# Token mixing written transposed, the channel stage without turns of u, and its convolution accumulated in PSUM

**Trace summary.** The page is one execution under the profiler, slowest core; times in us unless marked ns, Lnnn a source line. Parts: engine busy times, 40 slices in busy tenths (PEclk is TensorE's granted clock), DMA queues, the critical chain, the costliest instruction groups (busy, mean ns, idle before and its releaser), DMA issues. The chain is left out here.

```text
span 732.1 us, 13828 instructions
## 1 busy us (share of the span) xinstructions
PE 679.0 (93%) x3904; PEld 591.6 (81%) x3904; DVE 408.9 (56%) x988; ACT 294.4 (40%) x767; POOL 257.8 (35%) x331
## 2 busy tenths in 40 slices
PE   3999999999459999999999999977499999999997
PEld 2888888888447888888888888857499999999995
DVE  2677677677245545735556465531935744753770
ACT  3666666666233323323233223414334334425331
POOL 3645445446012212122121212303763364255222
PEclk9999999999779999999999999997789999999999
DMA  5555745655401001510330061153102202200111
GB/s 181 163 171 172 224 153 190 217 157 178 140 21 29 21 10 42 187 29 0 127 116 14 0 194 50 54 176 146 42 1 88 83 18 72 86 29 14 44 43 44
DMA packets 43841, 68.25 MB, mean 93 GB/s; under 512 B 3744, under 2 KB 20128, under 8 KB 43680
## 3 DMA queue, kind: packets, MB, share of 16 engines
q1 hardware_dynamic: 43808, 67.85, 28.6%
HBM read 48.97 MB, written 18.87 MB: 93 GB/s over the span
## 5 line engine op out<-in xcount | busy, mean ns | idle before, releaser
L852 POOL TENSOR_TENSOR z_lo<-z_raw,z_hi 128x512 fp32r<-128x512 f32 x48 | 61.4, 1300 | 213.2 <-ACT z_hi L886 213.2
L277 ACT ACTIVATE probs<-masked,neg_max 128x260 f32<-128x260 f32 (+1 forms) x192 | 92.7, 484 | 59.2 <-DVE neg_max L326 59.0
L1015 PE MATMUL acc<-z_hi,w2h 128*128 128x512 f32 x288 | 114.3, 397 | 0.0
L1015 PE MATMUL acc<-z_hi,w2l 128*128 128x512 f32 x288 | 112.3, 390 | 0.0
L1015 PE MATMUL acc<-z_lo,w2h 128*128 128x512 f32 x288 | 112.3, 390 | 0.0
L326 DVE CUSTOM_DVE_ANT_0 masked<-ps_s,mask 128x260 f32<-128x260 f32 (+1 forms) x192 | 69.4, 403 | 54.7 <-PE ps_s L401 51.3
L1292 DVE SCALAR_TENSOR_TENSOR taps<-m_raw,conv_w,taps 128x384 f32<-128x384 f32 x128 | 76.2, 668 | 0.0
L918 DVE TENSOR_TENSOR xT_lo<-ps_x,xT_hi 128x512 fp32r<-128x512 f32 x24 | 16.6, 691 | 98.9 <-ACT xT_hi L873 98.9
L1183 POOL TENSOR_TENSOR g_lo<-g_raw,g_hi 128x384 fp32r<-128x384 f32 x32 | 32.4, 1013 | 101.8 <-ACT g_hi L1230 101.7
L443 PE MATMUL ps_o<-v_sb,probsT 128*128 128x64 f32 x384 | 66.5, 268 | 0.0
L401 PE MATMUL ps_s<-k_sb,q_sb 64*128 64x260 f32 (+1 forms) x384 | 53.4, 398 | 11.5 <-POOL mask L214 11.5
(11 more groups left out here) (94 smaller groups left out, 1517.1 us busy)
## 6 DMA issues: line engine op xcount, KB each, us to landing
k_sb<-kT SPq DMA_DIRECT2D x16, 396.0 KB, 5.5
q_sb<-qT SPq DMA_DIRECT2D x16, 384.0 KB, 5.1
v_sb<-vP SPq DMA_DIRECT2D x16, 384.0 KB, 3.4
x_scratch<-x_sb SPq DMA_DIRECT2D x16, 384.0 KB, 4.4
x_nat<-x_scratch SPq DMA_DIRECT2D x24, 256.0 KB, 3.3
x_res<-x_scratch SPq DMA_DIRECT2D x24, 256.0 KB, 3.9
u_scratch<-u_sb SPq DMA_DIRECT2D x24, 256.0 KB, 2.9
u_nat<-u_scratch SPq DMA_DIRECT2D x8, 768.0 KB, 4.6
```

What stands on the lines that cost most here:

```text
L277: nc.scalar.activation(probs[e][:, i, lo:hi], masked[2 * t + e][:, lo:hi], ACT.Exp, bias=neg_max[:, s, e, i:i + 1], scale=-1.0, accum_out= ...
L852: nc.gpsimd.tensor_tensor(z_lo[s % ZR][:, part, :], z_raw[:, part, :], z_hi[s % ZR][:, part, :].bitcast(F32), ALU.subtract).then_inc(z_lo_ ...
L1015: last = nc.tensor.matmul(acc[t][:], l, r, start=s == 0 and m == 0 and a == 0, stop=s == T - 1 and m == 1 and a == 2)
```

**Timings so far.**

| what | value |
|---|---|
| time, median of 3 runs | 731.56 us (731.41 to 732.04) |
| profiled execution, time and span | 733.87 us, 732.1 us |
| TensorE matmul busy | 679.0 us (93%) |
| VectorE, ScalarE, GpSimd busy | 408.9, 294.4, 257.8 us |
| mean granted TensorE clock | 0.967 of full speed |
| TensorE waits from 480 us on | 9.2 us for g_raw, 4.4 us at the start of the last stage, 2.6 us for m_lo, 2.3 us for uT_lo, 2.3 us before the last outputs |
| VectorE, one relu and sum (one input in PSUM, output in SBUF) | 558 ns |
| VectorE, one convolution tap (all in SBUF) | 668 ns |
| granted clock at 490 to 505 us, 515 to 520, 525 to 535 | 0.53 to 0.57, 0.71, 0.50 |

**Reference program.**

```
# B, S, D = 4, 768, 512; x is the attention output, (B, S, D)
theta = x @ w_theta
zr, zi = x * np.cos(theta), x * np.sin(theta)
y = einsum('ts,bsd->btd', w_tok_r, zr) + einsum('ts,bsd->btd', w_tok_i, zi)
u = x + y
m = u + np.maximum(u @ w_ch, 0.0)

mp = concatenate([zeros((B, 4, D)), m], axis=1)       # causal, 5 taps
gate_pre = sum(conv_w[k] * mp[:, k:k + S, :] for k in range(5))
gate = 1 / (1 + np.exp(-gate_pre))
out = (gate * (m @ w_val)) @ w_out
```

**Modification.**

`mix_tokens` now makes the matmuls with z as the weights and the token matrix as the moving operand, so that the banks hold channels by tokens: four banks of 128 channels by 512 tokens, and two banks that each hold two blocks of 128 channels by 256 tokens. The residual x is then needed transposed: ScalarE copies each turned tile of x once more, it is stored to a DRAM scratch, and read back by banks. u goes to DRAM transposed, and `mix_channels` loads it so, with no turns and no copies of them out of PSUM. The PSUM banks of that stage are given out anew: channels and values share two, and four hold the convolution, whose taps now accumulate in PSUM and are issued between the relu sums. The gates come in two pairs between the copies of the outputs, and GpSimd makes the remainder of m before that of u.

```diff
+        xT_raw = [sb(f"xT_raw{r}", [P, CB, P]) for r in range(XR)]
...
-            def load_res(b, t, first=False):
-                if not first:
-                    sp.wait_ge(u_done, T * (b + 1) + t - RR + 1)
+            def bank_of(scr, b, j):
+
+                if j < CB:
+                    return scr[bass.ds(b, 1), j * P:(j + 1) * P, 0:C].rearrange("o p t -> (o p) t")
+                k = 2 * (j - CB)
+                return scr[bass.ds(b, 1), k * P:(k + 2) * P, C:S].rearrange("o (k p) t -> p (o k) t", p=P)
+
+            def two_halves(tile, j):
+                return tile[:] if j < CB else tile[:].rearrange("p (k t) -> p k t", k=2)
+
+            def load_res(b, j):
+
+                if j < RR:
+                    for t in range(T):
+                        sp.wait_ge(xT_out[t], 16 * (b + 1))
+                        sp.sem_inc(sp_gate2, 1)
+                sp.wait_ge(u_done, T * (b + 1) + j - RR + 1)
                 sp.sem_inc(sp_gate2, 1)
-                sp.dma_start(x_res[t % RR][:], x_scr[bass.ds(b, 1), t * P:(t + 1) * P, :]
-                             .rearrange("o p c -> (o p) c")).then_inc(res_in[t % RR], 16)
-
-            for t in range(RR):
-                load_res(0, t, first=True)
+                sp.dma_start(two_halves(x_res[j % RR], j), bank_of(xT_scr, b, j)).then_inc(res_in[j % RR], 16)
+
+            def store_xT(b, s):
+                sp.wait_ge(xT_raw_done, T * b + s + 1)
+                sp.sem_inc(sp_gate2, 1)
+                sp.dma_start(xT_scr[bass.ds(b, 1), :, s * P:(s + 1) * P].rearrange("o (k p) t -> p (o k) t", p=P),
+                             xT_raw[s % XR][:]).then_inc(xT_out[s], 16)
 
...
                     if s > 0 and not last:
                         load_x(b + 1, s - 1)
+                    if s < T - 3:
+                        store_xT(b, s + 3)
+                    elif not last:
+                        store_xT(b + 1, s + 3 - T)
+                    if s == T - 2:
+                        for j in range(RR):
+                            load_res(b, j)
...
-                    sp.dma_start(u_nat0[:], u_scr[0, 0:T // 2 * P, :]
-                                 .rearrange("(t p) c -> p t c", p=P)).then_inc(u_in0, 16)
...
+                    sp.dma_start(uT0[:], uT_scr[0, :, 0:S // 2].rearrange("(k p) t -> p k t", p=P)).then_inc(u_in0, 16)
+                for j in range(T):
+                    sp.wait_ge(u_done, T * (b + 1) + j + 1)
                     sp.sem_inc(sp_gate2, 1)
-                    sp.dma_start(u_scr[bass.ds(b, 1), t * P:(t + 1) * P, :].rearrange("o p c -> (o p) c"),
-                                 u_sb[t % RR][:]).then_inc(u_out[t % RR], 16)
-                    if t < T - RR:
-                        load_res(b, t + RR)
-                    elif not last:
-                        load_res(b + 1, t + RR - T)
+                    sp.dma_start(bank_of(uT_scr, b, j), two_halves(u_sb[j % RR], j)).then_inc(u_out[j % RR], 16)
+                    if j < T - RR:
+                        load_res(b, j + RR)
...
+            for t in range(3):
+                store_xT(0, t)
...
             def xT(b, s):
                 n = T * b + s
                 act.wait_ge(turned2, n + 1)
+                wait_count(act, xT_out[(s - XR) % T], 16 * (b + 1) if s >= XR else 16 * b)
+                nc.scalar.copy(xT_raw[s % XR][:], ps_x[:]).then_inc(xT_raw_done, 1)
                 wait_count(act, theta_done, n - XR + 1)
                 nc.scalar.copy(xT_hi[s % XR][:], ps_x[:]).then_inc(xT_hi_done, 1)
...
+            def block_of(s, k, bank, cols, first):
+
+                for m in range(2):
+                    at = ((1 - m) * T + s) * S
+                    w = (w2h[:, at + cols.start:at + cols.stop], w2l[:, at + cols.start:at + cols.stop])
+                    z = (z_hi[s % ZR][:, m, k * P:(k + 1) * P], z_lo[s % ZR][:, m, k * P:(k + 1) * P])
+                    for a, (l, r) in enumerate(split_passes(z, w)):
+                        last = nc.tensor.matmul(bank, l, r, start=first and s == 0 and m == 0 and a == 0,
+                                                stop=s == T - 1 and m == 1 and a == 2, skip_group_check=True)
+                return last
+
             def tokens(b, s):
-                n = T * b + s
-                pe.wait_ge(z_lo_done, 2 * n + 2)
-                for t in range(T):
+
+                pe.wait_ge(z_lo_done, 2 * (T * b + s) + 2)
+                for j in range(T):
                     if s == 0:
-                        pe.wait_ge(u_done, T * b + t + 1)
-                    for m in range(2):
-                        at = ((1 - m) * T + s) * S + t * P
-                        w = (w2h[:, at:at + P], w2l[:, at:at + P])
-                        z = (z_hi[s % ZR][:, m, :], z_lo[s % ZR][:, m, :])
-                        for a, (l, r) in enumerate(split_passes(w, z)):
-                            last = nc.tensor.matmul(acc[t][:], l, r, start=s == 0 and m == 0 and a == 0,
-                                                    stop=s == T - 1 and m == 1 and a == 2)
+                        pe.wait_ge(u_done, T * b + j + 1)
+                    if j < CB:
+                        last = block_of(s, j, acc[j][:], slice(0, C), True)
+                    else:
+                        for h in range(2):
+                            last = block_of(s, 2 * (j - CB) + h, acc[j][:, h * (S - C):(h + 1) * (S - C)],
+                                            slice(C, S), h == 0)
 
                     if s == T - 1:
                         last.then_inc(acc_done, 1)
-                    elif t == T - 1:
+                    elif j == T - 1:
                         last.then_inc(tok_done, 1)
...
-        def banks(name):
-            return [ctx.enter_context(nc.psum_tensor(f"{name}{r}", [P, 512], F32)) for r in range(2)]
-
-        ps_t, ps_c, ps_v, ps_o = banks("ps3_t"), banks("ps3_c"), banks("ps3_v"), banks("ps3_o")
+        def banks(name, count):
+            return [ctx.enter_context(nc.psum_tensor(f"{name}{r}", [P, 512], F32)) for r in range(count)]
+
+        ps_p, ps_o, ps_g = banks("ps3_p", 2), banks("ps3_o", 2), banks("ps3_g", CB)
...
                 n = 2 * b + c
-                wait_count(sp, turned, CB * (n - 1))
+                wait_count(sp, m_done, CB * (n - 1))
+                wait_count(sp, uT_lo_done, CB * (n - 1))
                 sp.sem_inc(sp_gate3, 1)
-                sp.dma_start(u_nat[c][:], u_scr[bass.ds(b, 1), c * L:(c + 1) * L, :]
-                             .rearrange("o (t p) c -> p (o t) c", p=P)).then_inc(u_in[c], 16)
+                sp.dma_start(uT[c][:], uT_scr[bass.ds(b, 1), :, c * L:(c + 1) * L]
+                             .rearrange("o (k p) t -> p (o k) t", p=P)).then_inc(u_in[c], 16)
...
                     lo_g(b, c)
+                    if (n := ahead(b, c, 1, last)):
+                        lo_m(*n)
                     if (n := ahead(b, c, 2, last)):
                         lo_u(*n)
-                    if (n := ahead(b, c, 1, last)):
-                        lo_m(*n)
...
-            def evac_u(b, c, k):
+            def hi_u(b, c, k):
                 n = 2 * b + c
-                act.wait_ge(turned, CB * n + k + 1)
-                wait_count(act, m_done, CB * (n - 1))
-                nc.scalar.copy(uT[c][:, k, :], ps_t[k % 2][:, 0:L]).then_inc(uT_done, 1)
+                if k == 0:
+                    act.wait_ge(u_in[c], 16 * (b + 1))
+                wait_count(act, mixed, CB * (n - 1))
                 wait_count(act, uT_lo_done, CB * (n - 1))
-                nc.scalar.copy(uT_hi[c][:, k, :], ps_t[k % 2][:, 0:L]).then_inc(uT_hi_done, 1)
+                nc.scalar.copy(uT_hi[c][:, k, :], uT[c][:, k, :]).then_inc(uT_hi_done, 1)
...
             def body(b, last):
                 for c in range(2):
                     nxt, nxt2 = ahead(b, c, 1, last), ahead(b, c, 2, last)
                     for k in range(CB):
                         hi_g(b, c, k)
-                        if nxt2:
-                            evac_u(*nxt2, k)
                     if nxt:
                         for k in range(CB):
                             hi_m(*nxt, k)
-                    evac_out(b, c)
+                    if nxt2:
+                        for k in range(CB):
+                            hi_u(*nxt2, k)
+                    evac_out(b, c, 0)
                     if nxt:
-                        gates(*nxt)
+                        gates(*nxt, 0)
+                        gates(*nxt, 1)
+                    evac_out(b, c, 1)
+                    evac_out(b, c, 2)
+                    if nxt:
+                        gates(*nxt, 2)
+                        gates(*nxt, 3)
...
+            def conv_tap(b, c, k, tap):
+
                 n = 2 * b + c
-                dve.wait_ge(m_done, CB * n + CB)
+                w = conv_w[:, k, tap:tap + 1]
+                src = m_raw[c][:, k, tap:tap + L]
+                if tap == 0:
+                    dve.wait_ge(m_done, CB * n + k + 1)
```

(171 more changed lines are left out.)

6 lines of the change are left out of this document (2 added, 4 removed).

**Predicted.** TensorE's instruction stream was taken to set the time in token mixing and the steady last stage, with a VectorE wait in that stage's first chunk. Terms -6.6 - 14 + 3.5 + 1 = -16 us gave 715.5 us, range 709 to 723.

**Outcome.** New time over old: 0.977, so faster.

The changed kernel takes 714.76 us (median of 4 runs, 714.39 to 714.98), against 731.48 us for the kernel before in the same session. The ratio is 0.977, with a 95% interval of 0.9753 to 0.9787. The two profiled spans, 732.1 and 712.8 us, differ by 19.3 us, some 2.6 us more than the medians; the kernel before had spans from 728.0 to 731.8 us in other runs.

The account below looks back on a forecast made before the run.

Parts of the forecast that it names:

- The turns: Last stage, TensorE's stream: four groups of 0.33 us per chunk removed, 6.6 us over the five chunks turned after the first values.
- The opening: Start of the last stage, 491.6 to 537.1 us: channels sooner, no turns, convolution ending sooner, less half clock; 14 us gained.
- Eight taps are issued before the fourth relu sum: Last stage's opening: eight taps precede that sum, about 14 operations of 0.56 us, 8 us, remain behind it.
- Part of the value products at half clock is avoided: Last stage's opening: part of the slow value products, 4.21 us for twelve against 2.09, is avoided; counted within the 14 us.
- The products of 256 columns: Token mixing: 576 matmuls of about 120 ns replace 288 of 228 ns, adding 3.5 us, if weight loads keep up.
- The strongest way to a slower kernel: Token mixing: 256-column matmuls go at the weight load's recorded 188 ns, +42.6 us, about 755 us; slower given 0.05.
- One more us in the first tiles of token mixing: Second ScalarE copy of the turned x (0.59 us) lies on the path only in the first tiles, plus 1 us.
- Sharing two banks adds no wait in the steady state: Steady last stage: VectorE needs about 16 us of a 25 us chunk, so sharing two banks should add no wait.
- the 16 us of VectorE work alone: Steady last stage: about 28 VectorE operations of 0.56 us make 16 us of a 25 us chunk.

**Why the prediction was right.**

The main cause of the gain is the opening of the last stage, where the first chunk goes through its steps alone. There the second chunk's channel products came 16.0 us sooner after the first chunk's (23.0 us in place of 39.0). In the kernel before, the 16 accumulating taps of the convolution took 16.4 us, as GpSimd worked beside most of them, and TensorE stood 9.2 us waiting for the gated product behind them. From its timelines and waits, the opening first, then a steady chunk in which GpSimd is idle:

```profile
512.53 16.36 DVE L1292 SCALAR_TENSOR_TENSOR taps<-m_raw,conv_w,taps 128x384 f32<-128x384 f32 x16
...
513.43 5.18 POOL L1167 TENSOR_TENSOR uT_lo<-uT,uT_hi 128x384 fp32r<-128x384 f32 x4
518.57 6.21 POOL L1199 TENSOR_TENSOR w_lo<-w_raw,w_hi 128x512 fp32r<-128x512 f32 x4
...
PE ps_v L1334 <- DVE g_raw L1301: 9.2, 1, 9.2
...
600.87 8.55 DVE L1292 SCALAR_TENSOR_TENSOR taps<-m_raw,conv_w,taps 128x384 f32<-128x384 f32 x16
```

The 16.4 us hold two paces. Nine taps took 1.27 to 1.56 us each from start to start, one for each of the nine GpSimd instructions beside them, which began at the same pace; once GpSimd stopped at 524.8 us, the last seven began 0.53 us apart. In the changed kernel, with the taps in PSUM and the same work on GpSimd beside them:

```profile
514.55 5.34 DVE L1320 SCALAR_TENSOR_TENSOR ps_g<-m_raw,conv_w,ps_g 128x384 f32<-128x384 f32 x10
...
514.14 3.90 POOL L1195 TENSOR_TENSOR uT_lo<-uT,uT_hi 128x384 fp32r<-128x384 f32 x4
518.01 5.03 POOL L1227 TENSOR_TENSOR w_lo<-w_raw,w_hi 128x512 fp32r<-128x512 f32 x4
```

In PSUM a tap took its 0.53 us beside GpSimd too, so the 14 taps behind the fourth relu sum end in 7.3 us. Two runs show it from both sides. The changed kernel with only its taps put back in SBUF took 11.7 us more. The kernel before with only GpSimd held back in that stretch did its 16 taps in 9.3 us, and its second chunk began 10.4 us sooner, though a later collision took 6.8 us of that away again and a lower clock at the end 1.6, so that the whole kernel gained only 2.0.

The Trainium skill, "SBUF — State Buffer", section "Who interferes with whom", says that a VectorE instruction with two SBUF inputs contends with a GpSimd instruction that reads SBUF, and that one with at most one SBUF input, outside the modes with two ports, does not. This trace agrees: with two inputs in SBUF an accumulating tap lasted 1.35 to 1.64 us beside GpSimd and 0.60 to 0.61 us without it, and with one input in PSUM the twelve of the opening lasted 616 to 620 ns each with GpSimd at work.

Point by point:

- The turns lie wholly on TensorE's path, 6.6 us over five chunks: right. With the turns of six chunks left out of the kernel before, it gained 8.1 us, 6.7 us for five; the stretch from the second chunk's channels to the end is 7.0 us shorter.
- The opening gives 14 us, with taps in PSUM at the 0.56 us of the relu sum: the mechanism was right, the size too small. It gave 17.2 us in the two profiles, from the last token product to the second chunk, and each of its four parts was somewhat more than expected. The first chunk's channel products began 1.2 us sooner (expected 1). They took 10.2 us in place of 12.5, with no turns among them (expected 1.6 less). The stretch from the fourth relu sum to the second pair of value products fell by 10.4 us, 18.8 to 8.4 (expected 8 to 10). That pair took 4.4 us in place of 7.7; of the difference 1.0 us were two groups of turns, and 2.3 the lower clock (expected 2.1 for the clock). The taps follow each other every 0.53 us, not 0.56.
- Eight taps are issued before the fourth relu sum: miscounted. There are six, and fourteen behind it; the sum went by the fourteen, which was right.
- Part of the value products at half clock is avoided: right. Before, after a wait of 9.2 us, twelve of them took 4.21 us in place of 2.09, with a granted clock of 0.50. Now TensorE has no wait for the gated product, and the granted clock from 520 to 535 us is 1.00.
- The products of 256 columns take 120 ns each and cost 3.5 us: the pace was right, the cost a little small. They start every 0.120 us. Split so in the kernel before, with nothing else changed, they cost 4.0 us, and in the profiles the token products take 4.5 us longer.
- The strongest way to a slower kernel, that these products go at the 188 ns recorded for a weight load: it did not come. 188 ns is how long one load lasts, and the next begins before it ends: those of the 256-column products start every 0.120 us. The pace of the products with 64 columns in attention, 0.11 us with fresh weights each, was the row that told it. The Trainium skill, "TensorE: Matmul & The Clock Gate", section "LDWEIGHTS (loading the stationary operand)", gives a load as its columns divided by 1.2, in ns; for 128 columns that is an estimate of 107 ns. The trace agrees: it is near the 0.11 us in attention, and below the 0.120 us of the 256-column products, which it therefore does not hold up.
- One more us in the first tiles of token mixing, from the second ScalarE copy: right. TensorE's waits for VectorE there, behind that copy, came to 8.1 us in each of the four profiles with the copy, and to 7.1 us in each of the four without it. In the two profiles compared above the first token product came only 0.4 us later, as that start also moves for other reasons: it lay at 222.5 to 224.8 us without the copy (mean 223.9) and at 224.7 to 225.4 with it (mean 225.0).
- Sharing two banks adds no wait in the steady state: right, there is none. But the margin is not that of the 16 us of VectorE work alone. With the taps in SBUF it hangs on VectorE's order: with the new order the steady chunks lost about 1 us in all, without a wait for the gated product. With the order of before, the same sharing and the same GpSimd order had TensorE wait 24.7 us for the gated product in seven waits, and the kernel took 746.2 us, more than before the change. I had not seen that the change moves GpSimd's remainder of u beside the taps.
- The order of the taps between the relu sums: worth 3.7 us with the taps in PSUM (six taps fewer behind the fourth relu sum, 3.1 us, and a part at the lower clock), and 20.4 us with them in SBUF. Putting the taps in PSUM was worth 11.7 us with the new order and 28.4 us with the old one, so the order is the smaller part of the gain, and no substitute for the other.

The sum of the terms was 16 us and the medians differ by 16.7; the profiles alone differ by 19.3. Against the profiles the gain in the opening was undersized by 3.2 us and the cost of the token products by 1.0. Part of the 3.2 belongs to the one profile of the kernel before, which is one of its longer runs: with only its token products split, the same stretch took 47.8 us in place of 49.6, so that the opening gave 15.4 to 17.2 us. The total is closer than its terms, as errors of either sign met in it.

**What to carry to other kernels.**

Where VectorE accumulates with both inputs in SBUF and GpSimd has work in the same stretch, read the pace of that instruction with and without GpSimd beside it before trusting its mean: here the mean duration of 668 ns hid a tap every 0.53 us in one place and every 1.27 to 1.56 us in another, and the slow place was the one on the path. Moving the accumulator to PSUM took the collision away, while moving GpSimd's work in time only moved it to the next victim. When one change has several parts, undo them singly and together: the order was worth 3.7 us or 20.4 us, by where the taps lay.

**What the runs showed of the hardware that I had not expected.**

A single small VectorE copy within SBUF (128x16, 174 to 175 ns elsewhere) lasted 6.11 us while GpSimd ran instruction after instruction without a gap, and ended when GpSimd did. It outlasted six of GpSimd's instructions of about 1.0 us. The Trainium skill, "SBUF — State Buffer", section "Who interferes with whom", says that, where the two collide, whichever issues first has the shared ports for its whole instruction and the other is blocked. By that the copy would have waited for one instruction, about 1 us, and what was measured, 6.1 us, decides.

The accumulating taps beside a like stream of GpSimd instructions did get their turn, one tap for each, and both engines went at one pace: every 1.27 to 1.31 us where GpSimd's instructions had 384 elements, and every 1.53 to 1.56 us where they had 512. Neighbours from the two timelines of the kernel before:

```profile
517.66 1.36 DVE L1292 SCALAR_TENSOR_TENSOR taps<-m_raw,conv_w,taps 128x384 f32<-128x384 f32 x1
...
517.29 1.32 POOL L1167 TENSOR_TENSOR uT_lo<-uT,uT_hi 128x384 fp32r<-128x384 f32 x1
```

Why the copy got no turn where the taps got one after each instruction, no run here shows.
